# Attention's values and the next group's scores interleaved on the four 64x64 quarters of TensorE

### Which function is being tuned?

```python
q_c, k_c, v_c = (a.reshape(B, H, nc, 64, D) for a in (q, k, v))
scores = scale * np.matmul(q_c, k_c.transpose(0, 1, 2, 4, 3))
scores = scores - np.max(scores, axis=-1, keepdims=True)
attn = np.exp(scores)
attn = attn / (np.sum(attn, axis=-1, keepdims=True) + 1e-09)
out = np.matmul(attn, v_c)
...
ch = np.maximum(xn @ w_ch1, 0.0) @ w_ch2      # 512 -> 2048 -> 512
...
h = np.maximum(x @ w_in, 0.0)                 # 512 -> 1024
```

### Which lines change?

At f = 4, 6 and 8 one function issues the values of a group and the scores of the next, pair by pair in turn. The values' matmuls write the other half of the partitions than they read, so they sit on the quarters (rows 0 to 63, columns 64 to 127) and (rows 64 to 127, columns 0 to 63). The scores keep their quarters, and each pair is stored in its neighbour's columns. The host swaps the two halves of v. The numbers of matmuls and bytes are the same. Both waits now stand ahead of all 32 matmuls, and both semaphores are raised at their end.

```diff
-            def scores(c, gl_):
-
-                qv_of, k_of, landed, count = group_at(c, gl_)
+            def score_pair(c, gl_, p):
+
+                qv_of, k_of, _, _ = group_at(c, gl_)
+                cols, to = slice(p * QC, (p + 1) * QC), slice((p ^ 1) * QC, ((p ^ 1) + 1) * QC)
+                for h in (slice(0, 64), slice(64, 128)):
+                    mm = nc.tensor.matmul(ps_score(c, gl_)[h, to], qv_of[h, cols], k_of[h, cols], start=True, stop=True)
+                return mm
...
+            def value_pair(c, gl_, p):
+
+                qv_of = group_at(c, gl_)[0]
+                g, i = divmod(p, KC)
+                to = slice(i * G2 + g * QC, i * G2 + (g + 1) * QC)
+                for u, e in ((slice(0, 64), slice(64, 128)), (slice(64, 128), slice(0, 64))):
+                    mm = nc.tensor.matmul(ps_val(c, gl_)[e, to], qv_of[u, (8 + p) * QC:(9 + p) * QC],
+                                          probT[u, p * QC:(p + 1) * QC], start=True, stop=True)
+                return mm
...
+            def values_and_scores(c, gl_):
+
+                values_wait(c, gl_)
+                scores_wait(c, gl_ + 1)
+                by_quarters()
+                for p in range(8):
+                    value_mm = value_pair(c, gl_, p)
+                    score_mm = score_pair(c, gl_ + 1, p)
+                value_mm.then_inc(value_done, 1)
+                score_mm.then_inc(score_done, 1)
...
                     if attend:
-                        if f in VALUE_AT:
+                        if f in VALUE_AT and f in SCORE_AT:
+                            values_and_scores(j + 1, VALUE_AT[f])
+                        elif f in VALUE_AT:
                             values(j + 1, VALUE_AT[f])
-                        if f in SCORE_AT:
+                        elif f in SCORE_AT:
                             scores(j + 1, SCORE_AT[f])
...
-    v_l = by_two(v.reshape(B, 4, 2, n, QC, DH).transpose(0, 3, 2, 4, 1, 5))
+    v_l = by_two(v.reshape(B, 4, 2, n, QC, DH)[:, :, ::-1].transpose(0, 3, 2, 4, 1, 5))
```

More of the change, by code:

```diff
@@ L387, in by_quarters, with scores_wait @@
                 pe.sem_inc(quarters_begun, 1)
-            def scores(c, gl_):
-                qv_of, k_of, landed, count = group_at(c, gl_)
+            def score_pair(c, gl_, p):
[4 more added lines that the diff above has]
+                return mm
+            def scores_wait(c, gl_):
+                _, _, landed, count = group_at(c, gl_)
                 pe.wait_ge(landed, count)
@@ L395, in scores @@
                     pe.wait_ge(sub_done, c * GP + gl_)
+            def scores(c, gl_):
+                scores_wait(c, gl_)
                 by_quarters()
                 for p in range(8):
[L398 to L401, removed]
+                    mm = score_pair(c, gl_, p)
                 mm.then_inc(score_done, 1)
@@ L414, in turn, with values_wait @@
                 mm.then_inc(turn_done, 1)
-            def values(c, gl_):
+            def value_pair(c, gl_, p):
[6 more added lines that the diff above has]
+                return mm
+            def values_wait(c, gl_):
                 pe.wait_ge(probT_done, c * GP + gl_ + 1)
@@ L420, in values @@
                     need(pe, x_done, gl_ - 1)
-                qv_of = group_at(c, gl_)[0]
+            def values(c, gl_):
+                values_wait(c, gl_)
                 by_quarters()
                 for p in range(8):
[L424 to L429, removed]
-                mm.then_inc(value_done, 1)
+                    mm = value_pair(c, gl_, p)
+                mm.then_inc(value_done, 1)
+            def values_and_scores(c, gl_):
+                values_wait(c, gl_)
+                scores_wait(c, gl_ + 1)
[5 more added lines that the diff above has]
+                score_mm.then_inc(score_done, 1)
             def feature_mean(c, n, done):
```

### What did one profiled run look like?

One profiled execution on the slowest core, in us unless ns is written; L12 is line 12 of the kernel. 1 busy time (PEld: TensorE's weight loads), 2 busy tenths in 40 slices (PEclk: granted clock), 3 DMA queues, 4 the chain that ended last, 5 costly groups with the idle time before them and its releaser, 6 DMA issues.

```text
span 1334.5 us, 20623 instructions
## 1 busy us (share of the span) xinstructions
PE 1313.9 (98%) x8460; PEld 1122.4 (84%) x8460; DVE 674.9 (51%) x1012; ACT 387.4 (29%) x621; POOL 68.6 (5%) x73
## 2 busy tenths in 40 slices
PE   5899999999999999999999999999999999999999
PEld 5788888888888888888888888888989989989997
DVE  4555543553543543544544544312966666666661
ACT  3534212212212212212212312212833333333330
POOL 0434000000000000000000000123000000000000
PEclk9999999999999999999999999999999999999999
DMA  9020020020020110110110100311101101101001
GB/s 367 29 72 25 31 71 24 31 71 24 31 71 24 36 66 24 47 55 24 55 47 24 55 24 0 131 64 51 53 16 61 67 16 59 67 16 59 31 17 56
DMA packets 29102, 69.65 MB, mean 52 GB/s; under 512 B 2448, under 2 KB 2448, under 8 KB 28560
## 3 DMA queue, kind: packets, MB, share of 16 engines
q1 hardware_dynamic: 24320, 59.79, 12.6%
q10 hardware_dynamic: 4752, 9.44, 1.8%
HBM read 50.35 MB, written 18.87 MB: 52 GB/s over the span
## 4 chain that ended last, share of the span: by engine, by line
PE 98%; DVE 1%; DMA 0%; ACT 0%; issue 0%; SPq 0%
PE ps L380 30%; PE ps L382 30%; PE ps L381 30%; PE ps L427 3%; PE ps L400 3%; PE ps L412 1%; PE ps L522 1%; DMA k_sb<-in_kk 0%; PE ps L450 0%; PE ps L442 0%; PE ps L436 0%; PE ps L435 0%; DVE row_max L785 0%; ACT square L665 0%; ACT x_next L660 0%; DVE prob_first L788 0%
## 5 line engine op out<-in xcount | busy, mean ns | idle before, releaser
L849 DVE SCALAR_TENSOR_TENSOR hl<-ps,hh 128x512 fp32r<-128x512 f32 x144 | 99.6, 692 | 350.8 <-ACT hh L606 350.8
L380 PE MATMUL ps<-xnh,w1h 128*128 128x512 f32 x576 | 228.6, 397 | 0.2 <-issue 0.2
L380 PE MATMUL ps<-hh,w2h 128*128 128x512 f32 x576 | 227.3, 395 | 0.0
L382 PE MATMUL ps<-xnh,w1l 128*128 128x512 f32 x576 | 224.7, 390 | 0.0
L381 PE MATMUL ps<-xnl,w1h 128*128 128x512 f32 x576 | 224.5, 390 | 0.0
L382 PE MATMUL ps<-hh,w2l 128*128 128x512 f32 x576 | 224.5, 390 | 0.0
L381 PE MATMUL ps<-hl,w2h 128*128 128x512 f32 x576 | 224.1, 389 | 0.0
L606 ACT ACTIVATE hh<-ps 128x512 fp32r<-128x512 f32 x144 | 86.0, 598 | 436.5 <-PE ps L382 434.4
L380 PEld LDWEIGHTS ps<-xnh,w1h 128*128 128x128 f32 x576 | 108.1, 188 | 24.3 <-DVE xnl L903 0.4
L382 PEld LDWEIGHTS ps<-hh,w2l 128*128 128x128 f32 x576 | 108.1, 188 | 23.0
L382 PEld LDWEIGHTS ps<-xnh,w1l 128*128 128x128 f32 x576 | 108.1, 188 | 22.8
(11 more groups left out here) (104 smaller groups left out, 1839.6 us busy)
## 6 DMA issues: line engine op xcount, KB each, us to landing
qv_sb<-in_qv SPq DMA_DIRECT2D x34, 512.0 KB, 3.4
x_scratch<-x_cur ACTq DMA_DIRECT2D x9, 1024.0 KB, 4.3
y_raw<-x_scratch SPq DMA_DIRECT2D x8, 1152.0 KB, 5.8
out<-o_sb SPq DMA_DIRECT2D x36, 256.0 KB, 2.0
k_sb<-in_kk SPq DMA_DIRECT2D x34, 256.0 KB, 3.5
w_raw<-in_w SPq DMA_DIRECT2D x8, 1024.0 KB, 14.0
wi_raw<-in_w_in SPq DMA_DIRECT2D x1, 2048.0 KB, 7.5
wo_raw<-in_w_out SPq DMA_DIRECT2D x1, 2048.0 KB, 8.4
```

Source lines behind the costliest of these rows:

```text
L380: nc.tensor.matmul(o, wh, xh, start=first, stop=False)
L382: return nc.tensor.matmul(o, wl, xh, start=False, stop=last)
L849: nc.vector.scalar_tensor_tensor(hl[:, f % RING, :], ps_hid(f), 0.0, hh[:, f % RING, :].bitcast(F32), ALU.max, ALU.subtract).then_inc(hl_d ...
```

### What were the times without the change?

| | us |
|---|---|
| time before, median of 3 (1335.64 to 1336.87) | 1335.9 |
| time of the profiled execution | 1336.29 |
| its span in the trace | 1334.5 |
| TensorE (PE) matmul busy | 1313.9 (98%) |
| TensorE weight load (PEld) busy | 1122.4 (84%) |
| VectorE (DVE) busy | 674.9 (51%) |
| ScalarE (ACT) busy | 387.4 (29%) |
| L380, L381, L382: the three float32r products, share of the chain of waits | 30% each |
| L400 (scores), L427 (values), share of the chain | 3% each |
| L412 (turn), share of the chain | 1% |

### What was expected?

TensorE was taken to bound the kernel; 24 merges x 0.9 us saved = 21.6 us, or 1314 us, raised to 1317 us in case four starts do not all fit a step. The range was 1312 to 1337 us.

### What happened to the run time?

Run time went down by 1.7%.

| | before | after |
|---|---|---|
| median, us | 1336.38 | 1313.91 |
| lowest to highest of four, us | 1335.64 to 1337.09 | 1312.85 to 1315.85 |
| span of the profiled execution, us | 1334.5 | 1311.8 |

The ratio after to before is 0.9834, with a 95% interval of 0.9817 to 0.9851: 22.5 us less. The spans differ by 22.7 us.

A forecast was written before the change was run, and what follows sets the result against it.

The forecast's parts named there:

- TensorE bounds the kernel and nothing there waits for data: Whole kernel and merges: TensorE holds 98% of the chain of waits, so time saved on small matmuls comes off the end.
- The spacing of the records shows a limit of the quarter and not of issue: Small matmuls of a merge: pairs start 50 to 60 ns apart, so two other quarters could work in the same 60 ns.
- The size, 0.9 us a merge: Each of 24 merges: 32 steps of about 60 ns halve to 16, so 2.01 us falls to some 1.1 us.
- the 3 us of gain held back because a step might not hold four starts: Merges: four starts per step may not all fit, so the forecast moves from 1314 us to 1317 us.
- The strongest rival: Merges: row halves shared, 32 steps stay, nothing gained, or about 1339.5 us with stalls; chances 0.28 within 0.2%, 0.10 slower.
- VectorE gets the values up to 1 us later and nothing follows: After a merge: values at most 1 us later, no new wait, as 12 products of 0.23 us precede the next turn.

### Why was the prediction right, and where it was loose?

The prediction was 1317 us with a range of 1312 to 1337; measured were 1313.91 us.

**The main cause.** In every run here one 64x64 quarter of TensorE starts a float32 record of 64 columns (a float32 matmul has two records in the trace) every 58 ns, a step, whether one, two or four quarters are in use. Before, the values of one group and the scores of the next (64 records, here called a merge) used the same two quarters, 32 steps; now they use all four, 16 steps. A stretch of 2.01 us becomes 1.09 us, 24 times: 22.1 us, against 22.5 us measured. With the merged code kept but the values put back on the scores' quarters the kernel took 1336.55 us, as much as before (1336.22 us beside it). With the same matmuls issued one quarter after the other it took 1367.16 us, 3.33 us a merge. What fills the 58 ns inside a quarter stays open: each record has a weight load of its own, and no run took it away.

**TensorE bounds the kernel and nothing there waits for data: right.** It held 98% of the chain of waits before and holds 98% after, and no other engine's work changed. The 22.1 us saved in the merges came off the end, as far as an interval of 19.9 to 24.5 us can tell.

**The spacing of the records shows a limit of the quarter and not of issue: right, and this carried the forecast.** Records started two at a time and then none for 50 to 60 ns. A limit at the mean of 29 ns a record (issue, or the loads of weights) is what the forecast had to rule out, and the bursts were its only evidence. The run on one quarter at a time settles it: such a limit would have left the merge at 2.0 to 2.2 us, and it took 3.33 us. After the change four records start within about 20 ns.

The Trainium skill, "TensorE: Matmul & The Clock Gate", section "Back-to-back issue gap", gives a floor of about 25 ns from one small matmul to the next. An estimate from that figure, if each record counts as one, is 64 x 25 ns = 1.6 us for a merge; counted by the program's 32 matmuls it is 0.8 us and would be no limit. The trace does not agree with the floor where the matmuls sit on different quarters: a value and a score record start 10 to 20 ns apart, and 64 records start within 163.58 - 162.64 = 0.94 us, 15 ns each.

**The size, 0.9 us a merge: right; the 3 us of gain held back because a step might not hold four starts: not needed.** The merge's 1.09 us is nearly the 1.08 us of a single group. The sum without that reserve was 1335.9 - 21.6 = 1314.3 us; that it comes within 0.4 us of the measured 1313.91 us is in part luck, since the saving is known to 2.3 us either way.

**The strongest rival, one row half takes one stream at a time and the merge keeps its 2.01 us: did not occur.** The merge took 1.09 us. In a run in which only the two quarters of one row half work at a time, a record of each starts 10 ns apart and the step is still 58 ns; a merge took 1.84 us; with turns it would have been 64 steps, 3.8 us. The same holds for two quarters of one column half that write different banks (1.84 us). The Trainium skill, "TensorEngine Tiling (Array Packing)", section "Key Properties", has it that different tiles execute weight loads and matmuls in parallel, and these runs agree with it for both kinds of neighbour.

**VectorE gets the values up to 1 us later and nothing follows: the second half right, the first too cautious.** Its copy of the values before the change:

```profile
167.56 0.69 DVE L807 COPY x_next<-ps 128x512 f32<-128x512 f32 x1 [2.97 <-PE ps L427]
```

It began 1.19 us after the first value record before (167.56 - 166.37) and 1.20 us after it now (163.84 - 162.64). The values are no later although the scores are mixed among them, because they do not compete for a quarter; the scores are ready nearly a microsecond earlier than they were, which brings nothing: VectorE takes them up 2.91 us after the first value record before and 2.92 us now. No wait was added. The slack was larger than forecast: between a merge and the next turn of the probabilities stand 36 of the big products and not 12, 8.30 us (168.38 to 176.68 before, 163.73 to 172.03 now).

### What carries over to other kernels?

Look at the starts of small matmuls and not at their mean spacing: starts in bursts with gaps between them were here the sign that a part of the array is the limit, and a second group on the unused part then cost 0.01 us. Put independent small products on all four quarters and let them alternate in program order; on the unused quarters but issued as one block behind the other, they gained 3.6 us here in place of 22.5. If operand and result must change halves for that, look for a layout that does it on the host, as the swapped halves of v do here.

### What did the runs show of the hardware that was not expected?

- The order in which matmuls start is not strictly that of the program. Behind work that waits for a busy quarter, work for a free one starts early, by about three steps of 58 ns: 0.17 us for each change of quarters. It was three steps whether one quarter or two were in use. With values and scores in two blocks the first score started at 167.73 us and the last value at 167.90 us; one quarter at a time, at 170.14 and 170.31 us. What sets the depth of three was not tried.
- Time of a merge by quarters in use at once: 3.33 us on one, 2.01 us on two (1.84 us where the pair of quarters changes once on the way), 1.09 us on four. All fit one sum: 0.16 us, plus 0.058 us for each step, less 0.17 us for each change of quarters. For one quarter that is 0.16 + 64 x 0.058 - 3 x 0.17 = 3.36 us, for four 0.16 + 16 x 0.058 = 1.09 us.
- Two streams in the same row half, and two outputs into the same column half in different banks, did not slow each other by anything that can be read from the trace: the step stayed 58 ns and the merge took 1.84 us in both cases.
